# Weight loads, hole semaphores and the wait for a sequence-end state in a fused linear-attention and two-layer MLP kernel

**Trace summary.** The page is one execution under the profiler, slowest core; times in us unless marked ns, Lnnn a source line. Parts: engine busy times, 40 slices in busy tenths (PEclk is TensorE's granted clock), DMA queues, the critical chain, the costliest instruction groups (busy, mean ns, idle before and its releaser), DMA issues.

```text
span 991.5 us, 23928 instructions
## 1 busy us (share of the span) xinstructions
PE 966.5 (97%) x9476; PEld 796.6 (80%) x9476; DVE 674.4 (68%) x1408; ACT 618.4 (62%) x1272; POOL 377.0 (38%) x663
## 2 busy tenths in 40 slices
PE   5988999999999999999999999999999999999998
PEld 4877888888888888888888888888888888888886
DVE  8987676666666566666663347877767777777775
ACT  5745555544545454445544658878777777787775
POOL 9987786667766666666500440000000000000000
PEclk9857999999999999999999999999999999999999
DMA  6443321211222122111004331100001000000000
GB/s 185 110 118 113 104 79 45 78 46 47 78 55 59 48 78 57 50 46 61 14 5 152 101 102 65 32 1 32 32 33 33 1 32 0 0 32 0 32 1 32
DMA packets 24611, 54.30 MB, mean 55 GB/s; under 512 B 4928, under 2 KB 12736, under 8 KB 24512
## 3 DMA queue, kind: packets, MB, share of 16 engines
q1 hardware_dynamic: 22688, 43.45, 15.1%
q10 hardware_dynamic: 1824, 9.47, 2.4%
HBM read 41.10 MB, written 9.44 MB: 51 GB/s over the span
## 4 chain that ended last, share of the span: by engine, by line
PE 92%; DVE 5%; issue 1%; SPq 1%; DMA 0%; ACT 0%; DVEq 0%; ACTq 0%
PE acc L1014 41%; PE hid L998 30%; PE lev L998 10%; PE lev L1056 7%; DVE scores L604 2%; PE tok L1073 2%; PE tok L1079 2%; DVE arena L314 1%; PE tok L1030 1%; SPq L324 1%; DMA x_parts<-y 0%; DVE state L583 0%; DVE diag L613 0%; DVE power L559 0%; ACT result L826 0%
## 5 line engine op out<-in xcount | busy, mean ns | idle before, releaser
L998 PE MATMUL hid<-x_parts,w_hi 128*128 128x512 f32 x864 | 291.6, 392 | 2.0 <-DMA x_parts<-y 2.0
L1014 PE MATMUL acc<-g_hi,w_hi 128*128 128x512 f32 x576 | 231.6, 402 | 0.0
L1014 PE MATMUL acc<-g_hi,w_lo 128*128 128x512 f32 x576 | 225.6, 392 | 0.0
L998 PEld LDWEIGHTS hid<-x_parts,w_hi 128*128 128x128 f32 x864 | 163.6, 189 | 37.6 <-DVE w_lo L691 2.1
L604 DVE COPY_PREDICATED scores<-mask,lev 64x128 f32<-64x128 int8 x420 | 149.9, 357 | 28.7 <-ACT scores L851 16.8
L998 PE MATMUL hid<-x_parts,w_lo 128*128 128x512 f32 x432 | 169.3, 392 | 0.0
L888 ACT ACTIVATE relu_neg<-hid 128x512 f32<-128x512 f32 x96 | 57.2, 596 | 175.5 <-PE hid L998 173.4
L697 DVE SCALAR_TENSOR_TENSOR hid<-relu_neg,neg_slope,hid 128x512 f32<-128x512 f32 x96 | 72.5, 755 | 135.2 <-ACT hid L889 134.9
L1014 PE MATMUL acc<-g_lo,w_hi 128*128 128x512 f32 x576 | 162.9, 391 | 0.0
L1014 PEld LDWEIGHTS acc<-g_hi,w_hi 128*128 128x128 f32 x576 | 108.4, 188 | 23.8 <-issue 0.2
L1014 PEld LDWEIGHTS acc<-g_lo,w_hi 128*128 128x128 f32 x576 | 108.5, 188 | 23.2
(11 more groups left out here) (91 smaller groups left out, 1348.1 us busy)
## 6 DMA issues: line engine op xcount, KB each, us to landing
w_raw<-weights SPq DMA_DIRECT2D x32, 384.0 KB, 3.5
arena<-rkv SPq DMA_DIRECT2D x24, 384.0 KB, 3.2
arena<-rk_t SPq DMA_DIRECT2D x48, 192.0 KB, 3.4
arena<-rkv SPq DMA_DIRECT2D x24, 192.0 KB, 2.6
x_dram<-result ACTq DMA_DIRECT2D x6, 768.0 KB, 3.6
arena<-x_dram SPq DMA_DIRECT2D x6, 768.0 KB, 4.5
out<-result ACTq DMA_DIRECT2D x6, 768.0 KB, 3.3
x_parts<-y SPq DMA_DIRECT2D x142, 16.0 KB, 1.9
```

The costliest lines, as they stand in the source:

```text
L998: last = nc.tensor.matmul(to[:, 0:TILE], w[:, j, kt * P:(kt + 1) * P], x[:, par, kt], start=x is x_hi and w is w_hi and kt == 0, stop=x is ...
L1014: last = nc.tensor.matmul(acc[d][:, 0:TILE], w[:, j, cols], g[:, j % RING], start=j == 0 and g is g_hi and w is w_hi, stop=j == STEPS - 1 ...
```

**Timings so far.**

- median of 3 executions: 992.8 us (990.84 to 994.2)
- the profiled execution: 993.24 us, span 991.5 us
- PE (matmul) busy: 966.5 us, 97%
- PEld (weight load): 796.6 us, 80%
- DVE: 674.4 us, 68%
- ACT: 618.4 us, 62%
- POOL: 377.0 us, 38%
- chain that ended last: PE 92%, DVE 5%, issue 1%, DMA queue of SP 1%

**Computes.**

```python
def _attn_ref(r, k, v, w, u):          # (4, 8, 768, 48)
    for t in range(S):
        cur = np.einsum('bhd,bhe->bhde', u[None] * kt, vt)
        y[:, :, t] = np.einsum('bhd,bhde->bhe', rt, state + cur)
        state = w[None, :, :, None] * state + np.einsum('bhd,bhe->bhde', kt, vt)

def _moe_ref(x, w_in, w_out, alpha):   # x (3072, 384), w_in (384, 2048), w_out (2048, 384)
    h = x @ w_in
    return (np.maximum(h, 0.0) + alpha * np.minimum(h, 0.0)) @ w_out

def _moe2_ref(x, w_in, w_out):
    h = x @ w_in
    return (h * np.tanh(softplus(h))) @ w_out
```

**Change tried.** The weight loads 6 and 7 are issued ahead of the hole fills of chunk 4. In the unit that follows chunk 3, `x_lo_part` moves from behind the fourth pick to behind the second, and ScalarE's `fill_diagonal` of the next unit moves behind `x_hi_part` and the two hole fills. The hole semaphores, one for each parity of the chunk, become one for each parity and feature third (`k`), and the first step of a tile waits for those of a third ahead of that third's first matmuls. `attend` of a chunk that ends a sequence no longer waits for the state update that belongs to that chunk (a memset of the next state).

```diff
@@ -194,7 +194,7 @@
         mask_done = sem("mask_done")
         state_done = sem("state_done")
         av_done = sem("av_done")
-        holes_in = [sem(f"holes_in{i}") for i in range(2)]
+        holes_in = [[sem(f"holes_in{i}_{k}") for k in range(KT)] for i in range(2)]
         ylo_done = sem("ylo_done")
         xhi_done = sem("xhi_done")
         xlo_done = sem("xlo_done")
@@ -286,7 +286,7 @@
             return banks.rearrange("p q (u n) -> p (q u) n", u=2)[:, :, first:first + QUARTER * (1 + l // (LEVELS - 1))]
 
         third = KT * CHUNK
-        per_chunk = 16 * 2 * KT
+        per_chunk = 16 * 2
 
         def scale_queries(engine, par, x, early=False):
 
@@ -322,7 +322,7 @@
                 first = HALF * q + (HALF - D) * k
                 holes = x_parts[HALF * q + D:HALF * (q + 1), odd, :, k, cc * CHUNK:(cc + 1) * CHUNK]
                 engine.dma_start(holes.bitcast(F32), y3[first:first + HALF - D, c % 2].bitcast(F32)
-                                 ).then_inc(holes_in[c % 2], 16)
+                                 ).then_inc(holes_in[c % 2][k], 16)
 
 
         @block.sync
@@ -386,7 +386,7 @@
             for i in (4, 5):
                 load_weights(i)
 
-            weights_at = {6: ((), (6, 7, 8)), 7: ((9, 10), (11, 12)), 8: ((13, 14), (15,))}
+            weights_at = {6: ((6, 7), (8,)), 7: ((9, 10), (11, 12)), 8: ((13, 14), (15,))}
             for c in range(CHUNKS_PER_TILE + 2, CHUNKS):
                 if c + 1 < CHUNKS:
                     load_rk(c + 1)
@@ -661,7 +661,7 @@
                     if x == 0:
                         advance_state(c, token_bank(0, c))
                     if ends and x == 0:
-                        between = lambda n: x_lo_part(c - 1, 0, c - 1, token_bank(0, c - 1)) if n == LOW - 1 else None
+                        between = lambda n: x_lo_part(c - 1, 0, c - 1, token_bank(0, c - 1)) if n == 2 else None
                     pick_scores(v, 0, between)
                     if not ends:
                         level = scale_half(c + 1, x, False)
@@ -855,7 +855,8 @@
 
                 columns = slice(cc * CHUNK, (cc + 1) * CHUNK)
                 act.wait_ge(av_done, PER_CHUNK * (c + 1))
-                reached(act, holes_in[c % 2], per_chunk * (c // 2))
+                for k in range(KT):
+                    reached(act, holes_in[c % 2][k], per_chunk * (c // 2))
                 nc.scalar.activation(y3[0:ROWS, c % 2, 0], bank[0:ROWS, third:third + CHUNK], ACT.Copy)
                 nc.scalar.activation(x_hi[0:ROWS, odd, :, columns],
                                      bank[0:ROWS, 0:third].rearrange("p (k n) -> p k n", k=KT),
@@ -873,11 +874,13 @@
                         split_hi(slot_before[v])
                     copy_high(v, 0)
                     if x == 0:
-                        fill_diagonal(v + 1)
+                        if c < CHUNKS_PER_TILE:
+                            fill_diagonal(v + 1)
                         if c > 0:
                             x_hi_part(c - 1, 0, c - 1, token_bank(0, c - 1))
                         if c == CHUNKS_PER_TILE:
                             fill_holes(act, c - 1, ((1, 1), (1, 2)))
+                            fill_diagonal(v + 1)
 
             def tile1(t):
                 for j in range(STEPS):
@@ -985,15 +988,15 @@
 
                 if slots is not None:
                     lo_split_reached(pe, slots)
-                if holes is not None:
-                    for i in range(2):
-                        pe.wait_ge(holes_in[i], holes)
                 if split is not None:
                     pe.wait_ge(xhi_done, split)
                 for x in (x_hi, x_lo):
                     if x is x_lo and split is not None:
                         pe.wait_ge(xlo_done, split)
                     for kt in range(KT):
+                        if holes is not None and x is x_hi:
+                            for i in range(2):
+                                pe.wait_ge(holes_in[i][kt], holes)
                         for w in (w_hi, w_lo) if x is x_hi else (w_hi,):
                             last = nc.tensor.matmul(to[:, 0:TILE], w[:, j, kt * P:(kt + 1) * P], x[:, par, kt],
                                                     start=x is x_hi and w is w_hi and kt == 0,
@@ -1064,7 +1067,7 @@
                 bank = token_bank(rep, c)
                 begins = c % PER_SEQUENCE == 0
                 pe.wait_ge(v_in[c % 2], 16 * (c // 2 + 1))
-                pe.wait_ge(state_done, 2 * (c + 1))
+                pe.wait_ge(state_done, 2 * c if ends_sequence(c) else 2 * (c + 1))
                 reached(pe, rstate_done, v - 1)
                 for p in (2 * x, 2 * x + 1):
                     places = [bank[HALF * q:HALF * q + D, CHUNK * p:CHUNK * (p + 1)] for q in range(2)]
```

**Estimate beforehand.** TensorE, busy for 97% of the span, was taken to bound the kernel; 1.66 + 1.5 + 2 = 5.2 us, less a little for new waits, made 4.8 us. Forecast: 988.0 us, range 984.6 to 991.6 us (8 in 10).

**After the run.** About level: a run takes 0.21% less time than it did.

| | before | with the change |
|---|---|---|
| median | 992.45 us (986.52 to 995.02, 20 executions) | 990.31 us (989.51 to 991.89, 20 executions) |
| ratio to before | | 0.9979 (95% interval 0.9969 to 0.9989) |
| the profiled execution | 993.24 us, span 991.5 us | 989.51 us, span 987.7 us |

The change makes the kernel 2.1 us faster, 0.1 to 0.3%; the forecast was 4.8 us. The two profiled executions lie 3.8 us apart, more than the medians, so they show where time went better than how much. Part of that is the clock: the mean granted clock of the profiled execution before is 0.980, where 63 other executions of that kernel average 0.986; after it is 0.988, where the 20 executions average 0.986.

A forecast was written before the change was run, and what follows sets the result against it.

The forecast's parts named there:

- The holes: Start of the first MLP: its first matmul no longer waits for chunk 3's last hole; the whole 1.66 us goes.
- The picks: Ahead of the MLP's first attend: ten picks, ending at 88.01 us, stay in place relative to the rest.
- The memset wait and weight 6: Ahead of the MLP's first attend: memset wait goes, weight 6 comes earlier; about 1.5 of 3.22 us goes.
- The clock: Behind the 3.22 us gap: halving it keeps the higher level sometimes, otherwise shortens the slow stretch; 2 us.

**Why the prediction was right in direction and more than twice too large.**

The forecast was 4.8 us: 1.66 us for a wait on the holes of chunk 3, 1.5 us of a 3.22 us wait ahead of the first attend in the MLP, and 2 us of clock, less a little. Measured were 2.1 us (992.45 to 990.31 us, ratio 0.9979, interval 0.9969 to 0.9989). The range, 984.6 to 991.6 us, held the time.

In what follows, a split is VectorE's computing of the low part of one weight slot (`split_lo`, one tensor_tensor of 128x768), and the picks are its ten copies of scores that the first attend in the MLP needs.

**Main cause of the outcome.** The change took 1.9 us out of TensorE's waits around the start of the first MLP (4.88 to 2.96 us in the traces), nearly the measured 2.1 us; a wait of 0.37 us on holes at the start of a later tile, at 525 us, went too. It took out no more because VectorE was held by GpSimd just behind. The split of weight slot 3 reads two inputs from SBUF; it takes 0.95 us when free, took 2.97 us before and 4.12 us after, and ended at 76.24 and 76.08 us, 0.73 us after GpSimd began the first instruction behind a pause for its own semaphore (75.51 and 75.35 us). The ten picks behind it began at 84.19 and 84.05 us, so TensorE, 1.3 us ahead, met them with a wait of 2.42 us. That this hold set the picks is shown by the change with GpSimd made to stand aside for the splits of slots 3 and 4: slot 3's took 1.34 us, the picks began at 81.05 us, and the wait of 2.42 us was gone. The kernel took 990.61 us all the same, since slot 7's split then took 5.23 us and TensorE waited 3.51 us one attend later.

**The holes: right in kind, smaller in size.** The prediction took the whole wait of 1.66 us; 1.12 us of it went (0.54 us were left), and the MLP started 1.31 us earlier. With this part alone the kernel was 3.9 us faster by the medians (ratio 0.9967, interval 0.9948 to 0.9987), the only part whose gain is clear of noise.

**The picks: wrong, and this is the step that failed first.** The prediction let the picks "stay, in place relative to the rest", so that the earlier start and the shorter gap would add up. They stayed in absolute time (84.05 against 84.19 us), and the gap gave 0.80 us in place of 1.5 us. Of 3.16 us in both waits 1.92 us came.

**The memset wait and weight 6: right as a mechanism, of no use alone.** With only the state wait relaxed the wait was 1.50 us, but the time did not move (ratio 0.9993, interval 0.9974 to 1.0013): ScalarE stood until weight 6 landed at 88.48 us, and the next attend waited 3.12 us for its picks. With only the weight loads moved it did not move either (0.9997, 0.9982 to 1.0012), since TensorE waited 3.56 us until the memset. What the two do together without the hole parts was not tried.

**The clock: the term most out of size.** It was to give 2 us because the gap would halve and the higher level would be kept in some executions. The gap only went from 3.22 to 2.42 us, and in the two profiled executions the clock fell from its higher to its lower level behind it again, for about 6.5 instead of 10 us. Over all executions nothing shows: the mean granted clock is 0.986 without and with the change, and the waits that went (1.92 and 0.37 us in the traces) are all of the 2.1 us. That the clock can be kept is so: with the hole parts alone the profiled execution stayed at the higher level behind waits of 2.53 and 2.09 us. What decides it stays open. The comparison of one pair of traces with medians is rough.

**What the holds cost.** In a variant the ten splits of the first MLP read PSUM as their second input (the same size, just ahead of the step's own low part; `w_lo` then holds other numbers). Every one of them took 0.95 us, no wait of TensorE between 71 and 112 us was over 0.4 us, the clock stayed at its higher level there, and the kernel with the change took 984.66 us, 5.6 us under the change itself (ratios 0.9923 and 0.9979 to before). By an estimate the traces account for it: the wait of 2.42 us is gone, and so is the slow stretch behind it, which cost half of its 6.5 us, or 3.2 us. The kernel before took 987.42 us that way, so the change is worth 2.8 us there. The holds thus cost more than twice what the change brings, but they explain only about 0.7 of the missing 2.7 us. Free of them the kernel before has a wait of only 0.80 us ahead of the attend in place of 3.22 us, and no fall of the clock to win back: most of what the forecast hoped to win there had been caused by the held splits and not by what the change removes. The variant also moves the split ahead of the step's low part; that move was not run by itself, so a share of it in the 5.6 us is not ruled out.

The Trainium skill, "SBUF — State Buffer", section "SBUF: two separate sides", says that a VectorE instruction with two SBUF inputs and a GpSimd instruction that reads SBUF exclude each other at a shared port pair, and that the one which starts first has it for its whole instruction. The traces agree that it is the second SBUF input that matters: 0.95 us from PSUM, up to 6.47 us from SBUF. They differ in how long it lasts: the 4.12 us spanned several of GpSimd's instructions of 0.4 to 1.0 us, not one.

**What stays open.** What decides whether a split is held until GpSimd pauses is not settled: in the kernel before, the split at 82.48 us got through in 1.79 us in the middle of a run of GpSimd, and with the hole parts alone slot 3's did so in 0.95 us. And the whole change (ratio 0.9979) was no faster than its hole parts alone (0.9967); the intervals overlap, so this may be noise.

**What to carry to other kernels.**

When a wait of the bounding engine is shortened, ask of each instruction behind it whether it follows that engine or keeps its own time; here the next engine was paced by a third, and the gain stopped there. An instruction that takes three times its median once is a better target than the wait that it causes: count it before the wait. Here that was seen only in a variant whose low parts are wrong, so a correct remedy is still to be found. Delaying the other engine did not cure the hold: with GpSimd made to stand aside for two and then four splits the hold moved from slot 3 to slot 7 and to slot 11, growing from 4.12 to 5.23 and 6.47 us, and the kernel took 990.61 and 992.63 us against 990.31 us.

**What the runs showed of the hardware.**

- A VectorE tensor_tensor of 128x768 with both inputs in SBUF takes 0.95 us, or up to 6.47 us while GpSimd runs without a pause, though not every time: at 82.48 us of the kernel before it took 1.79 us within such a run. All nine that took over 2 us in the traces of these kernels (2.27 to 6.47 us) ended 0.73 to 0.74 us after GpSimd began the instruction behind its next semaphore wait; for those of 2.97, 4.12, 4.76, 5.23 and 6.47 us it began at 75.51, 75.35, 94.54, 95.71 and 119.90 us. With one input in PSUM it took 0.95 us beside the same GpSimd work, whose instructions of 112x128 kept their 0.40 to 0.47 us.
- The other way round GpSimd waits: six of its instructions of 112x128 took 3.16 us in place of 2.43 us where two-input splits passed.
- The granted clock fell to its lower level late in, or just behind, TensorE's waits of 3.22 us (before) and 2.42 us (after), and not in 41 us in which no wait was over 0.82 us. The length of the wait alone does not settle it: with the hole parts alone it stayed at the higher level behind 2.53 and 2.09 us, and in the kernel before it fell with waits of 1.20 and 1.37 us in the attention stage.
